# Attention phase of a one-core kernel: unrolled, two chunks per group in the front work, state summed in PSUM, output made transposed

**Trace summary.** One profiled execution on the slowest core, in us unless ns is written; L12 is line 12 of the kernel. 1 busy time (PEld: TensorE's weight loads), 2 busy tenths in 40 slices (PEclk: granted clock), 3 DMA queues, 4 the chain that ended last, 5 costly groups with the idle time before them and its releaser, 6 DMA issues.

```text
span 843.7 us, 10450 instructions
## 1 busy us (share of the span) xinstructions
PE 780.1 (92%) x3636; PEld 645.7 (77%) x3636; DVE 411.5 (49%) x624; ACT 290.2 (34%) x487; POOL 339.6 (40%) x275
## 2 busy tenths in 40 slices
PE   1489887899889999999999999999999999999998
PEld 0288776788878787788888888888888888788886
DVE  4998999997435765746553212212122122121222
ACT  5676566754244435345532111111111111111110
POOL 2665655572157333580005154262462452520210
PEclk9976778775789999999999999999999999999999
DMA  3213211320041111130001020120110101000111
GB/s 102 64 60 103 75 59 59 92 88 20 1 152 51 50 50 50 50 102 12 0 0 51 1 62 24 38 63 14 50 43 27 56 26 37 12 13 0 50 35 52
DMA packets 22627, 39.94 MB, mean 47 GB/s; under 512 B 2880, under 2 KB 10688, under 8 KB 22592
## 3 DMA queue, kind: packets, MB, share of 16 engines
q1 hardware_dynamic: 20768, 33.20, 12.9%
q0 software_dynamic: 1824, 6.29, 2.3%
HBM read 37.10 MB, written 2.36 MB: 47 GB/s over the span
## 4 chain that ended last, share of the span: by engine, by line
PE 66%; issue 2%; DVE 2%; POOL 1%; DMA 0%; DVEq 0%; POOLq 0%
PE o_bank L911 11%; PE h_bank L911 11%; PE o_bank L913 11%; PE o_bank L912 11%; PE h_bank L913 11%; PE h_bank L912 11%; POOL wh L137 0%; DVE gl L845 0%; DVE acc L859 0%; DMA dpe<-dp 0%; DVE gf L839 0%; DVE sp L833 0%; DVE yo L863 0%; POOL wl L140 0%; DVE yo L903 0%
## 5 line engine op out<-in xcount | busy, mean ns | idle before, releaser
L888 DVE SCALAR_TENSOR_TENSOR gl<-h_bank,gh 128x512 fp32r<-128x512 f32 x96 | 66.4, 691 | 295.0 <-ACT gh L811 295.0
L911 PE MATMUL h_bank<-xh,wl 128*128 (+1 forms) x432 | 171.9, 398 | 3.6 <-DVE ones L823 3.5
L911 PE MATMUL o_bank<-gh,wl 128*128 128x512 f32 x432 | 170.0, 394 | 3.9 <-DVE gl L845 3.9
L811 ACT ACTIVATE gh<-h_bank 128x512 fp32r<-128x512 f32 x96 | 57.4, 598 | 337.4 <-PE h_bank L913 337.4
L913 PE MATMUL h_bank<-xh,wh 128*128 (+1 forms) x432 | 171.2, 396 | 0.0
L912 PE MATMUL h_bank<-xl,wh 128*128 (+1 forms) x432 | 170.3, 394 | 0.0
L913 PE MATMUL o_bank<-gh,wh 128*128 128x512 f32 x432 | 168.9, 391 | 0.0
L912 PE MATMUL o_bank<-gl,wh 128*128 128x512 f32 x432 | 168.8, 391 | 0.0
L140 POOL TENSOR_TENSOR wl<-stg,wh 128x512 f32 (+1 forms) x72 | 98.3, 1366 | 9.6 <-POOL wh L137 7.6
L911 PEld LDWEIGHTS o_bank<-gh,wl 128*128 128x128 f32 x432 | 81.1, 188 | 23.7 <-DVE gl L845 5.6
L911 PEld LDWEIGHTS h_bank<-xh,wl 128*128 128x128 f32 x432 | 81.7, 189 | 22.7 <-issue 3.9
(11 more groups left out here) (101 smaller groups left out, 965.9 us busy)
## 6 DMA issues: line engine op xcount, KB each, us to landing
stg<-weights SPq DMA_DIRECT2D x72, 256.0 KB, 2.6
dpe<-dp POOLq DMA_DIRECT2D x15, 256.0 KB, 3.6
t_ar<-re_rows SPq DMA_DIRECT2D x12, 192.0 KB, 2.4
t_ai<-im_rows SPq DMA_DIRECT2D x12, 192.0 KB, 2.5
t_q<-q_rows SPq DMA_DIRECT2D x12, 192.0 KB, 3.7
t_k<-k_rows SPq DMA_DIRECT2D x12, 192.0 KB, 3.8
t_v<-v_rows SPq DMA_DIRECT2D x12, 192.0 KB, 2.6
yo<-dp POOLq DMA_DIRECT2D x3, 768.0 KB, 4.8
```

What stands on the lines that cost most here:

```text
L811: act.activation(gh[:, f % NH, :], h_bank[f % NH][:], ACT.Relu).then_inc(g_hi, 1)
L888: dve.scalar_tensor_tensor(gl[:, f % NH, :], h_bank[f % NH][:], 0.0, gh[:, f % NH, :].bitcast(F32), ALU.max, ALU.subtract).then_inc(g_read ...
L911: pe.matmul(dst, wt_l, in_h, start=start, stop=False)
```

**Old kernel.**

| | before |
|---|---|
| median of 3 runs | 849.14 us (846.88 to 851.96) |
| span of the profiled execution | 843.7 us, 10450 instructions |
| TensorE matmul busy | 780.1 us (92%), 3636 instructions |
| VectorE busy | 411.5 us (49%), 624 instructions |
| ScalarE busy | 290.2 us (34%), 487 instructions |
| GpSimd busy | 339.6 us (40%), 275 instructions |
| mean granted TensorE clock | 0.935 of full speed |
| DMA | 39.94 MB, 47 GB/s over the span |

**Task.**

```python
mag = sqrt(a_re*a_re + a_im*a_im)
scale = minimum(mag, 0.999) / (mag + 1e-06)
a_re_n, a_im_n = a_re*scale, a_im*scale
for t in range(S):                       # per batch and head
    new_re = ar*S_re - ai*S_im           # S is 48x48, complex
    new_im = ar*S_im + ai*S_re
    S_re, S_im = new_re + outer(k[t], v[t]), new_im
    y[t] = q[t] @ S_re
x = attention output as (B*S, H*D)
x = softplus(x @ w_in) @ w_out
out = sum over e of p[:, e:e+1] * (maximum(x @ w1[e], 0) @ w2[e])
```

**Patch.** The attention phase is rewritten; the dense layers stay. The loop is unrolled. The elementwise front work (decay and phase) is issued for groups of chunks, two chunks at once after the first two; its formulas are rearranged so that some operations fall away. The sums' carried row and both sums are handled in one piece for the two halves. The products of q and k with cosine and sine become one operation each, q on VectorE and k on GpSimd. The state is accumulated in PSUM over the chunks of a batch and copied out by ScalarE. The output is computed transposed: the state and v, spread into zero-padded columns (176 for each head), are the stationary operand, and transposed q or the masked scores are the moving one, so the three transposes of the output and its copy are gone. A head that straddles two 128-row blocks of the output is multiplied twice, so there are ten matmuls where eight were. Both copies of the transposed q and k are on ScalarE and cover all eight heads.

```diff
+HP = 176
+BLOCK_HEADS = ((0, 1, 2), (2, 3, 4, 5), (5, 6, 7))
+GROUPS = ((0, 1), (1, 1), (2, 2), (4, 2), (6, 2), (8, 2), (10, 2))
...
+        steps = sb("steps", [P, 4, 2, DM], F32, att)
+        t_v = sb("t_v", [P, 2, H * HP], F32, att)
+        state = sb("state", [2 * D, H * HP], F32, att)
...
+            b_sum = ps.enter_context(nc.psum_tensor("b_sum", [P, 2, 512], F32))
+            b_q = ps.enter_context(nc.psum_tensor("b_q", [P, H, P], F32))
+            b_k = ps.enter_context(nc.psum_tensor("b_k", [P, H, P], F32))
+            b_y = ps.enter_context(nc.psum_tensor("b_y", [P, 512], F32))
+            b_st = ps.enter_context(nc.psum_tensor("b_st", [P, 512], F32))
...
+                def grow_shrink(c):
+                    wait(act, "sums", c + 1)
+                    wait(act, "q_e", c - 1)
+                    if c == CB + 1:
+                        act.wait_ge(done["ends"], 16)
+                    act.activation(grow[:, c % 2], sums[:, 0], ACT.Exp).then_inc(done["grow"], 1)
+                    wait(act, "k_e", c - 1)
+                    act.activation(shrink[:, c % 2], sums[:, 0], ACT.Exp, scale=-1.0).then_inc(done["shrink"], 1)
+
+                def to_round(c):
+                    wait(act, "sums", c + 1)
+                    wait(act, "q_p", c - 3)
+                    wait(act, "k_p", c - 3)
+                    act.activation(turn[:, c % 4, 0], sums[:, 1], ACT.Identity, bias=round_bias
+                                   ).then_inc(done["round"], 1)
+
+                def turn_rows(c):
+                    wait(act, "tk", c + 1)
+                    wait(act, "scores", c)
+                    act.copy(kt[:].rearrange("p h t -> p (h t)"),
+                             b_k[0:2 * D].rearrange("p h t -> p (h t)")).then_inc(done["kt"], 1)
+                    wait(act, "tq", c + 1)
+                    wait(act, "y", c - 1)
+                    act.copy(qt[:, c % 2].rearrange("p h t -> p (h t)"),
+                             b_q[0:2 * D].rearrange("p h t -> p (h t)")).then_inc(done["qt"], 1)
+
+                def keep_state(c):
+                    if c in states:
+                        wait(act, "kv", c + 1)
+                        wait(act, "y", c + 1)
+                        act.copy(spread(state[:]), heads(b_st[0:2 * D, 0:DM])).then_inc(done["state"], 1)
+
+                def high_rows(c):
+                    wait(act, "y", c + 1)
+                    act.copy(xh[:, :, tok(c)], b_y[:, 0:DM].rearrange("p (k t) -> p k t", k=KC)
+                             ).then_inc(done["xh"], 1)
...
+                def keys(c):
+                    wait(pool, "sincos", group_of(c) + 1)
+                    wait(pool, "k_e", c + 1)
+                    wait(pool, "tk", c - 1)
+                    wait(pool, "kv", c - 1)
+                    pool.tensor_tensor(kp[:, c % 2], pairs(t_k[:, c % 3]), turned(c), ALU.mult
+                                       ).then_inc(done["k_p"], 1)
...
-                        dve.tensor_scalar(state[:], state[:], keep[0:2 * D, bass.ds(f + 1, 1)], None,
-                                          ALU.mult).then_inc(done["kept"], 1)
...
+                def rows(c):
+                    if c:
+                        wait(dve, "theta", group_of(c) + 1)
+                        wait(dve, "logr", group_of(c) + 1)
+                        wait(dve, "sums", c)
+                        if batch_start[c]:
+                            return
+                        wait(dve, "shrink", c)
+                        wait(dve, "round", c)
+                        row = steps[FIRST:FIRST + 1, c % 4]
+                        dve.tensor_tensor(row, sums[LAST:LAST + 1], row, ALU.add).then_inc(done["rows"], 1)
+
+                def fraction(c):
+                    wait(dve, "round", c + 1)
+                    dve.scalar_tensor_tensor(turn[:, c % 4, 1], turn[:, c % 4, 0], ROUND, sums[:, 1],
+                                             ALU.subtract, ALU.subtract).then_inc(done["frac"], 1)
+
+                def queries(c):
+                    wait(dve, "sincos", group_of(c) + 1)
+                    wait(dve, "q_e", c + 1)
+                    wait(dve, "tq", c)
+                    dve.tensor_tensor(qp[:], pairs(t_q[:, c % 3]), turned(c), ALU.mult).then_inc(done["q_p"], 1)
+
+                def causal(c):
+                    wait(dve, "scores", c + 1)
+                    wait(dve, "y", c)
+                    dve.tensor_tensor(am[:], b_q[:], tri.unsqueeze(1).broadcast_to([P, H, P]), ALU.mult
+                                      ).then_inc(done["am"], 1)
+
+                def low_rows(c):
+                    wait(dve, "xh", c + 1)
+                    dve.tensor_tensor(xl[:, :, tok(c)], b_y[:, 0:DM].rearrange("p (k t) -> p k t", k=KC),
+                                      xh[:, :, tok(c)].bitcast(F32), ALU.subtract).then_inc(done["xl"], 1)
+
                 dve.wait_ge(loaded_c, 16)
-                pipeline(dve, period)
+                for p in range(NG + 2):
+                    summed, turning = chunks_of(p - 1), chunks_of(p - 2)
+                    for c in summed[:1]:
+                        rows(c)
+                    if p < NG:
+                        a, a_re, a_im = of_group(s1, p), of_group(t_ar, p), of_group(t_ai, p)
+                        ln, rm, ep, w = of_group(s2, p), of_group(s3, p), of_group(s4, p), of_group(s5, p)
+                        now = of_group(steps, p)
+                        wait(dve, "re2", p + 1)
+                        wait(dve, "im2", p + 1)
+                        dve.tensor_tensor(a, a, ln, ALU.add).then_inc(done["m2"], 1)
+                    for c in summed[:1]:
+                        fraction(c)
+                    for c in summed[1:]:
+                        rows(c)
+                    if p < NG:
+                        wait(dve, "rmag", p + 1)
+                        wait(dve, "m2", p + 1)
+                        dve.scalar_tensor_tensor(a, a, -0.5, rm, ALU.mult, ALU.mult).then_inc(done["mag0"], 1)
+                        wait(dve, "mag0", p + 1)
+                        dve.scalar_tensor_tensor(w, a, -2.0, rm, ALU.mult, ALU.mult).then_inc(done["magerr"], 1)
+                        wait(dve, "magerr", p + 1)
+                        dve.scalar_tensor_tensor(a, w, 3.0, a, ALU.subtract, ALU.mult).then_inc(done["mag"], 1)
+                        wait(dve, "mag", p + 1)
+                        dve.tensor_scalar(w.bitcast(U32), a_re.bitcast(U32), 0x7FFFFFFF, None, ALU.bitwise_and
+                                          ).then_inc(done["absre"], 1)
+                        wait(dve, "absre", p + 1)
+                        dve.scalar_tensor_tensor(a, w, TINY, a, ALU.max, ALU.add).then_inc(done["den"], 1)
+                    for c in turning[1:]:
+                        queries(c)
+                    for c in turning[:1]:
+                        causal(c)
+                    if p < NG:
+                        dve.tensor_scalar(ln, ln, LN_CLIP, 0.5, ALU.min, ALU.mult).then_inc(done["half"], 1)
+                        wait(dve, "half", p + 1)
+                        wait(dve, "lneps", p + 1)
+                        dve.tensor_tensor(now[:, :, 0], ln, ep, ALU.subtract).then_inc(done["logr"], 1)
+                    for c in turning[:1]:
+                        if c:
+                            low_rows(c - 1)
+                    if p < NG:
+                        wait(dve, "rden0", p + 1)
+                        dve.tensor_tensor(a, a, w, ALU.mult).then_inc(done["denerr"], 1)
+                        dve.tensor_tensor(w, a_im, w, ALU.mult).then_inc(done["airden"], 1)
+                        wait(dve, "airden", p + 1)
+                        dve.scalar_tensor_tensor(a, a, 2.0, w, ALU.subtract, ALU.mult).then_inc(done["tan"], 1)
+                    for c in summed[1:]:
+                        fraction(c)
+                    if summed:
+                        part = of_group(turn, p - 1)
+                        wait(dve, "frac", summed[-1] + 1)
+                        dve.tensor_scalar(part[:, :, 0].bitcast(U32), part[:, :, 1].bitcast(U32), 0x7FFFFFFF, None,
+                                          ALU.bitwise_and).then_inc(done["abs"], 1)
+                    if p < NG:
+                        dve.tensor_scalar(rm, a_re, 0.0, -2.0 / PI, ALU.is_lt, ALU.mult).then_inc(done["neg"], 1)
+                    for c in summed[:1]:
+                        queries(c)
+                    if p < NG:
+                        wait(dve, "neg", p + 1)
+                        wait(dve, "atan", p + 1)
+                        dve.scalar_tensor_tensor(a, rm, 1.0 / PI, a, ALU.add, ALU.mult).then_inc(done["signed"], 1)
+                        wait(dve, "signed", p + 1)
+                        dve.scalar_tensor_tensor(now[:, :, 1], rm, -PI / 4, a, ALU.mult, ALU.add
+                                                 ).then_inc(done["theta"], 1)
+                    for c in turning[1:]:
+                        causal(c)
```

(134 more changed lines are left out.)

516 lines of the change are left out of this document (189 added, 327 removed).

**After the run.** The kernel now needs 0.76% more time.

The changed kernel took 853.87 us (median of 17 runs, 851.92 to 855.00) and the kernel before 847.34 us (17 runs, 841.02 to 857.12). The ratio is 1.0076, with a 95% interval of 1.0052 to 1.0099: 0.8% slower.

What follows compares the result with a forecast made beforehand. The prediction took VectorE, then TensorE after the change, to bound the attention phase: 2.1 us over about nine chunks, 19 us, plus 4 us in the fill, make 23 us from 849, so 826 us, range 804 to 844.

Steps and rivals of the forecast that it cites:

- The step that failed: Steady attention phase: the busiest engine sets the pace, TensorE becoming the limit, so a chunk takes about 14.6 us instead of 16.7.
- The stretching: VectorE in the attention phase: operations lengthened while GpSimd works, put at 2 us of a chunk after the change.
- VectorE's load: VectorE per attention chunk: group operations about 6.4 us, other operations about 4.2, stretching 2, so 12.6 us needed.
- TensorE's load: TensorE per attention chunk: 14.0 us before, score and output products add 1.3, dropped output transposes take 0.85 away: 14.4 us.
- half clock: Rival, attention output products: clock at half speed, twenty take 10.2 us, chunk 19.5, about 872 us; slower had chance 0.08.
- The fill gains 4 us: Start of the attention phase: two periods of fill keep their dependent chain and shrink a little, saving 4 us.
- The drain gains nothing: End of the attention phase: the drain is already TensorE's, so the change saves no time there.

**Why the prediction was wrong.**

The change makes the kernel 0.8% slower (853.87 us for 847.34; ratio 1.0076, 1.0052 to 1.0099); 826 us were forecast. The main cause: in the middle of the attention phase a chunk took 16.54 us, not 14.6, because no engine's load sets the pace. Each group of chunks is one serial round through VectorE, TensorE, ScalarE and back; the order of the queues, the waits between the engines and the VectorE operations that are stretched while GpSimd works set its length. So the middle gained 0.2 us a chunk, and the rounds of a single chunk at the start lost more than that.

- The step that failed: that a chunk takes what the busiest engine needs, so that TensorE becomes the limit with 14.6 us. Over the six middle chunks one took 16.54 us (16.72 before), with VectorE busy for 13.5 of them (82%) and TensorE for 12.0 (73%). What is missing is waiting inside the round: VectorE idled for 3.0 us a chunk. With one chunk per group a round took 22.7 us where a pair takes 32 to 34, with VectorE busy for 68% of the time and TensorE for 56%, and the time rose to 911.6 us; with one round less (six pairs) the ratio fell by 1.0%. The kernel before was busy on VectorE for 87.5 of 90 us, so there its load did set the pace.
- The stretching was mis-sized (3.2 us a chunk for 2.0) and, more so, misplaced: it was added to the load of an engine that was not to be the limit, and so cost nothing in the forecast. It lies on the round. Without GpSimd's splits in the middle a chunk took 15.10 us for 16.54, and with the splits in the drain the changed kernel took 843.1 us, level with the kernel before (ratio 0.9976, 0.9939 to 1.0013). In the kernel before the same splits hardly stretched VectorE (87.38 of 90 us busy without them, 87.50 with them), so they are part of the difference; how large a part in the measured time stays open. The waits remain without them: 15.10 us a chunk, with neither engine busy for more than 78%.
- VectorE's load was forecast at 12.6 us a chunk, 10.6 of clean work and 2 of stretching. The shortest round holds 13.0 (9.8 and 3.2), and the six middle chunks 13.5 each.
- TensorE's load was over-estimated: 14.4 us a chunk forecast, 12.0 to 12.3 measured. Ten products took 2.40 us and not 2.55, and the granted clock was 0.89, not 0.77, from 90 to 180 us; the traces don't say how the 2 us divide between such terms. The half clock that was feared for the output products came in one set of products of the middle alone (4.63 us at 169.3, at a granted clock of 0.50). With the right loads the same rule would have given a chunk of 13.5 us, further off still.
- "The fill gains 4 us" was wrong in its sign: by the decay sum of chunk 4 (the matmul that sums its decay over time) it lost 9.1. The rounds with single chunks at the start begin 17 us apart, and the next rounds, of 24 and 29 us, turn only one chunk each. Six pairs, which have no such start, had chunk 4 summed 5.7 us earlier and chunk 10 7.1.
- "The drain gains nothing" held in sum: from the decay sum of chunk 10 to the dense layers 57.1 us for 57.6. It was in part luck, as TensorE ran at a granted clock of 0.50 for 11.7 us of the drain before. Its shape did change: behind the last phase sum stand 43.1 us of work where 21.1 stood, as with pairs more of the last chunks is left to turn and multiply, while that sum comes 14.5 us earlier. The depth of the drain can't be taken away by itself: with the single chunks moved to the end 37.1 us stood there, the last sum came 10.8 us later, and the kernel took 859.6 us.
- The products are a part of the cost: with eight for ten, the dense layers started 3.3 us earlier in the profile and the ratio fell by 1.0%. The unrolling is none (1.0012, 0.9958 to 1.0065).
- The rival of the half clock was added up too low: 2.8 us over nine chunks make 874 us, not 872; and the 14.4 us of the sum became 14.6 without a reason. Neither changes the account.

Together: 9.1 us lost in the fill, 1.1 gained in the middle, 0.5 in the drain, so the dense layers start 7.5 us later in the profiles; the medians differ by 6.5.

Moving the second chunk forward in three queues didn't shorten the rounds that were profiled (31.2, 37.9 and 31.7 us), though the ratio fell by 0.9%; the wait went from the fraction to the scores, and when the front work was put ahead of the mask it went to the transposes behind the mask. So the round seems to have several closing paths of nearly the same length. A bound for it without them was not measured.

**What to carry to other kernels.**

When an engine with 97% busy time is relieved, ask what the period is without it: follow one item through all queues to the point where the next may start, waits included, and compare that with each engine's load. Larger groups share a round's fixed waits and deepen the drain; fewer rounds won here, shallower ends did not. Work on GpSimd that VectorE doesn't wait for can still cost VectorE time (10.6 us of 81.2 here, 1.1 of 97.6 in the kernel before), and did best where VectorE is idle: with six pairs, the reordered queues and the splits in the drain the kernel took 834.4 us, 1.2% less than before.

**What was not expected of the hardware.**

An operation of VectorE over 768 columns with two SBUF inputs takes 0.96 us alone and up to 2.58 us while GpSimd multiplies over 768 columns (2.58 us); one over 1024 columns that reads PSUM keeps its 1.22 us (at 130.80 us, beside GpSimd's work). The price of an operation on VectorE was thus set by when it ran more than by its size.
